# Attention outputs in four quarters of the array, transposed one head at a time, one double step deep, with some distance tables on GpSimd

## The chip, the cores and the metric

The kernel runs on one core of one Trainium2 chip. The metric is the device time of one execution in microseconds. TensorE (PE, with its weight loads PEld), VectorE (DVE), ScalarE (ACT), GpSimd (POOL) and SyncE (SP, which here only issues DMAs) each work through their own list of instructions in order, and meet through semaphores.

## The reference

Attention with a window and a few global keys, then two dense layers. A query sees the keys before it up to `n_local` = 96 back, itself, and the first `n_global` = 8 keys; a slope per head times the distance is taken off the scores.

```
scores = scale * q @ k^T;  scores += -slope[head] * dist;  scores[~keep] = -1e9
a = softmax(scores);  x = (a @ v) as 1536 rows of 512           # 2 batches, 8 heads, 768 tokens, width 64
h = x @ w_in1;  g = max(h, 0) + alpha * min(h, 0);  x = g @ w_out1       # 512 -> 2048 -> 512
h = x @ w_in2;  g = (a0+a1*h+a2*h2+a3*h3) / (1+|b0|*|h|+|b1|*h2+1e-6);  out = g @ w_out2
```

## The kernel before

Tokens are cut into 12 tiles of 128 and 3 blocks of 512 (four tiles). A **double** is one tile and two pairs of heads, so four heads; its two pairs are called p = 0, 1 and the two heads of a pair h = 0, 1. A block has 8 doubles, d = 0 to 7. A tile sees at most 232 keys: 96 before it, 8 global ones, its own 128. For a query in the first half of the tile (a = 0) and one in the second half (a = 1) 168 of them matter: 104 that both halves share and 64 of the half's own. The first tile of a batch has only its own 128 keys ("alone"; two tiles of the 12, so four doubles).

A double goes through these steps: **score** (PE, `score_pair`, 64 rows by 64 columns of the array at a time, into the two banks `ps_w`), **shift** (DVE, distances added and row minimum taken), **exp** (ACT), **norm** (DVE: row sums, reciprocal, and the product with it, written to `prob`), **turn_prob** (PE transposes, then ACT copies to `probT`), **attend** (PE, probabilities times values `vv`), then x_hi (ACT) and x_lo (DVE), which split the result into two float32r parts for the dense layers. In the attend of before a pair's head takes one half of the array's columns; first come 4 matmuls over 104 rows and 128 tokens, then 8 over 64 rows and 64 tokens (`L583` and `L592`). A float32 matmul is run as two passes, so the profile shows 8 and 16.

The attention of block 0 runs by itself at the start (the first stage; functions with `first_` in their names, scores in `ps_y`). That of blocks 1 and 2 is woven into the first dense layer of the block before. `block_events` makes 64 places there: for each of 16 chunks m of 128 hidden units two half-outputs `y` (`L726`, `L728`) and two half-hiddens `h` (`L693`), each half being 6 matmuls of 512 columns. A table sets behind which place a step of a double stands, on each engine's list:

```
at = START + int(d * GAP)                  # START 3, GAP 6.2
score at;  exp at + 1;  norm at + 4;  turn_prob of the two pairs at + 8 and at + 10
attend at START + int((d + 2) * GAP)       # the place of score(d + 2); the last one at + 11
```

On DVE `gate1` (two instructions, `L1156` and `L1158`, after a chunk's `h`) and `split1` (`L1165`, after ACT's `L878`) stand between those steps. Block 2 and the second layer have no attention woven in. GpSimd rounds the weights of the first layer (`rounded1`, `remainder1`); `behind_norm(d)` makes it wait in the first stage for a norm. DMAs are issued by SP in a written order; `load_v` waits until the values of two doubles earlier have been used.

Of the kernel before, what the change touches and what calls it, by code (L numbers as in the profile page):

```python
# [49 lines left out]
FILLS = 5  # L50
# [7 lines left out]
START, GAP = 3, 6.2  # L58
TURNS = 8, 10
# [14 lines left out]
def build_program(nc, qk, vt, reach, w_in1, w_out1, alpha, w_in2, w_out2, ab, out):  # L74
    ctx = ExitStack()
    with ctx:
# [65 lines left out]
        with ExitStack() as first:  # L142
            ident = sb("ident", [P, P], F32, first)
            keys = sb("keys", [P, 2, PAIRS, QK], F32, first)
            vv = sb("vv", [P, 2, HEADS * DH], F32, first)
            prob = sb("prob", [P, 2, 2, 2 * SLOTS], F32, first)
# [22 lines left out]

        ps_o = psum("ps_o", [P, 512])  # L170
# [13 lines left out]
        def first_t(i):  # L184
            return ps_h[:, i % 2]

        def first_place(d):
            return (ps_s if d % 2 else ps_o)[:, 0:2 * P]

        def first_o(d):  # L190
            return first_place(d).rearrange("p (a t) -> p a t", a=2)
# [13 lines left out]

        def turned_width(ab, d):

            return 2 * P if alone(ab, d) else 3 * P
# [34 lines left out]
        dist_ready = sem("dist_ready")  # L243
        scales_ready = sem("scales_ready")
# [78 lines left out]
        for d in range(DOUBLES):  # L323
# [4 lines left out]
            place(at + 4, 4, "norm", d)  # L328
            for p, lag in enumerate(TURNS):
                place(at + lag, lag, "turn_prob", 2 * d + p)  # L330
            place(START + int((d + 2) * GAP) if d < DOUBLES - 1 else at + 11, 12, "attend", d)

        def in_order(place):

            return sorted(placed.get(place, []), key=lambda x: (x[0] // 2 if x[2] == "turn_prob" else x[0], x[1]))
# [77 lines left out]
        def _(sp):  # L413
# [16 lines left out]
            def load_v(u):  # L430
                t, g = divmod(u, 2)
                mine = slice(2 * g * P, (2 * g + 2) * P)
                into, source = (slice(0, 1), slice(2, 3)) if t % TPB == 0 else (slice(0, 2), slice(0, 2))
                if u >= 2:
                    sp.wait_ge(attended, 2 * u - 2)
                sp.dma_start(vv[:, into, mine], vt[t, :, source, mine]).then_inc(v_in[g], 16)
# [68 lines left out]
            def general_path():  # L505
# [5 lines left out]
                with sp.Fori(0, TPB) as qt:  # L511
                    with sp.Fori(0, BATCH) as batch:
                        for pair in range(PAIRS):
# [7 lines left out]
                            values = vt[bass.ds(batch * TPB, TPB), :, 2, pair * P:(pair + 1) * P].rearrange("j p d -> p j d")  # L521
# [18 lines left out]
        def _(pe):  # L540
# [21 lines left out]
            def turn_pair(place, rows, ab, d):  # L562


                if alone(ab, d):
                    for h in range(2):
                        cut = slice(h * P, (h + 1) * P)
                        mm = pe.transpose(place[:, cut], rows[:, cut], ident[:, :])
                    return mm
                pe.transpose(place[0:BOTH, 0:P], rows[:, 0:BOTH], ident[:, :])  # L570
                pe.transpose(place[0:BOTH, P:2 * P], rows[:, SLOTS + EDGE:2 * SLOTS], ident[:, :])  # L571
                return pe.transpose(place[:, 2 * P:3 * P], rows[:, BOTH:SLOTS + EDGE], ident[:, :])  # L572

            def attend_double(place, turned, ab, d):
# [4 lines left out]
                for p in range(2):  # L579
                    for h in range(2):  # L580
                        cols = slice((2 * (pair + p) + h) * DH, (2 * (pair + p) + h + 1) * DH)
                        rows = slice(0, P if alone(ab, d) else BOTH)
                        mm = pe.matmul(place[DH * h:DH * h + DH, p * P:(p + 1) * P], vv[rows, 0, cols],  # L583
                                       turned[p][rows, h * P:(h + 1) * P], start=alone(ab, d) or p == 0, stop=alone(ab, d))
                if alone(ab, d):
                    return mm
                for p in range(2):
                    for a in range(2):
                        for h in range(2):
                            rows, half = slice(EDGE * h, EDGE * h + EDGE), EDGE * a  # L590
                            at = (pair + p) * P + a * DH
                            mm = pe.matmul(place[DH * h:DH * h + DH, p * P + half:p * P + half + EDGE], vv[rows, 1, at:at + DH],  # L592
                                           turned[p][rows, 2 * P + half:2 * P + half + EDGE], start=False, stop=(p == 1 and a == 1))
# [19 lines left out]
            def first_turn_prob(d):  # L613
                if d == 0:
                    pe.wait_ge(zeroed, FILLS)
                for p in range(2):
                    i = 2 * d + p
# [3 lines left out]
                    turn_pair(first_t(i), prob[:, d % 2, p, :], 0, d).then_inc(prob_turned, 1)  # L621

            def first_attend(d):
# [3 lines left out]
                if d >= 2:  # L627
                    pe.wait_ge(x_ready, 2 * d - 2)
                attend_double(first_place(d), [first_probT(2 * d + p) for p in range(2)], 0, d).then_inc(attended, 2)
# [23 lines left out]
            def turn_prob(ab, i):  # L653
                s, p = STEPS * ab + i, i % 2
                if p == 0:
                    pe.wait_ge(prob_ready, s * 2 + 4)
                    pe.wait_ge(x_ready, s)
                else:
                    pe.wait_ge(probT_ready, s)
# [890 lines left out]
```

## Time and profile before

| what | value |
|---|---|
| time, median of 3 runs | 608.09 us (607.95 to 608.82) |
| profiled execution, its own time | 608.54 us |
| its span, first to last instruction | 606.8 us |
| busy, share of span | PE 98%, PEld 79%, DVE 68%, ACT 49%, POOL 48% |
| chain that ended last, by engine | PE 92%, DVE 2%, ACT 1%, POOL 1%, DMA 1% |
| granted TensorE clock, mean | 0.999 |

The span is what the trace covers; the time has 1.7 us more around it. The chain is followed back from the last instruction: 92% of it is PE at work.

### The profile page before, as it was taken

What the parts mean: (1) busy time and instruction counts of PE and PEld (TensorE: products, weight loads), DVE (VectorE), ACT (ScalarE), POOL (GpSimd) and SP (SyncE); (2) the same over time, 40 slices, a digit from 0 to 9 for tenths busy, and PEclk for the clock granted to TensorE, in tenths of its full rate; (3) what the DMA queues carried; (4) which work ended last, traced back from release to release, by engine and by line L of the source; (5) the groups of instructions that cost most, each with busy time, mean ns of one, the idle gap of its engine ahead of it and who ended that gap; (6) DMA issues with size and microseconds to landing.
All of it is one profiled execution on the core that took longest, in us unless ns stands there. A gap on an engine that the chain in (4) does not pass through costs nothing.

```text
span 606.8 us, 9744 instructions
## 1 busy us (share of the span) xinstructions
PE 594.6 (98%) x3479; PEld 480.9 (79%) x3479; DVE 410.9 (68%) x661; ACT 300.2 (49%) x661; POOL 291.4 (48%) x244
## 2 busy tenths in 40 slices
PE   7899999999999999999999999999999999999996
PEld 3678777778778878888888888888888888888884
DVE  7946555545565555464545599888599888599884
ACT  6823343423334343211110677677587766687662
POOL 4598374000000000023444788876488766587672
PEclk9999999999999999999999999999999999999999
DMA  8573351210211000213323200000100000100001
GB/s 281 176 244 121 113 199 48 61 41 0 67 44 60 18 18 19 70 35 105 96 85 97 70 0 1 2 0 2 69 0 0 0 0 0 69 1 1 1 1 71
DMA packets 24989, 34.71 MB, mean 57 GB/s; under 512 B 1904, under 2 KB 16752, under 8 KB 24944
## 3 DMA queue, kind: packets, MB, share of 16 engines
q1 hardware_dynamic: 24656, 33.87, 17.2%
q8 instruction: 26, 0.43, 0.3%
q10 hardware_dynamic: 288, 0.26, 0.1%
q14 instruction: 19, 0.16, 0.1%
HBM read 30.98 MB, written 3.15 MB: 56 GB/s over the span
## 4 chain that ended last, share of the span: by engine, by line
PE 92%; DVE 2%; ACT 1%; POOL 1%; issue 1%; DMA 1%; POOLq 0%; DVEq 0%; ACTq 0%
PE ps_h L693 32%; PE ps_y L726 22%; PE ps_y L728 20%; PE ps_o L693 5%; PE ps_s L693 5%; PE ps_o L583 2%; PE ps_w L547 2%; PE ps_o L592 1%; ACT prob L826 1%; DMA nn_i<-in_reach 1%; PE ps_h L640 1%; PE ps_o L572 1%; PE ps_o L571 1%; PE ps_o L570 1%; DVE prob L1096 0%
## 5 line engine op out<-in xcount | busy, mean ns | idle before, releaser
L693 PE MATMUL ps_h<-xy_hi,win_hi 128*128 128x512 f32 (+1 forms) x280 | 111.6, 399 | 0.3 <-DVE g L1158 0.3
L1360 POOL TENSOR_TENSOR win_lo<-stage,win_hi 128x1024 fp32r<-128x1024 f32 x8 | 19.2, 2406 | 188.0 <-DVE win_hi L1148 188.0
L693 PE MATMUL ps_h<-xy_hi,win_lo 128*128 128x512 f32 (+1 forms) x280 | 109.3, 390 | 0.0
L693 PE MATMUL ps_h<-xy_lo,win_hi 128*128 128x512 f32 (+1 forms) x280 | 109.3, 390 | 0.0
L1367 POOL TENSOR_TENSOR denom<-denom,q_abs 128x512 f32<-128x512 f32 x48 | 62.6, 1304 | 62.6 <-ACT denom L898 62.6
L1172 DVE RECIPROCAL ps_h<-denom 128x512 f32<-128x512 f32 x24 | 80.6, 3360 | 17.1 <-POOL denom L1367 16.6
L878 ACT ACTIVATE g_hi<-g 128x512 fp32r<-128x512 f32 x48 | 30.3, 632 | 103.6 <-PE ps_y L726 61.8
L726 PE MATMUL ps_y<-g_hi,wout_hi 128*128 128x512 f32 x192 | 77.5, 403 | 0.3 <-ACT g_hi L878 0.3
L1156 DVE TENSOR_SCALAR g<-ps_h,alpha_sb 128x512 f32<-128x512 f32 x48 | 36.0, 751 | 60.0 <-PE ps_h L693 56.9
L726 PE MATMUL ps_y<-g_hi,wout_lo 128*128 128x512 f32 x192 | 75.0, 391 | 0.0
L728 PE MATMUL ps_y<-wout_hi,g_hi 128*128 128x512 f32 x192 | 74.8, 390 | 0.0
L728 PE MATMUL ps_y<-wout_lo,g_hi 128*128 128x512 f32 x192 | 74.7, 389 | 0.0
L1165 DVE TENSOR_TENSOR g_lo<-g,g_hi 128x512 fp32r<-128x512 f32 x48 | 36.6, 762 | 49.7 <-ACT g_hi L878 49.5
L1372 POOL TENSOR_TENSOR numer<-numer,p_low 128x512 f32<-128x512 f32 x48 | 62.0, 1292 | 3.8
L1369 POOL TENSOR_TENSOR numer<-numer,h_sq 128x512 f32<-128x512 f32 x48 | 62.1, 1294 | 0.0
L693 PEld LDWEIGHTS ps_h<-xy_hi,win_hi 128*128 128x128 f32 x280 | 52.6, 188 | 11.7 <-issue 0.6
L693 PEld LDWEIGHTS ps_h<-xy_hi,win_lo 128*128 128x128 f32 x280 | 52.6, 188 | 11.2
L693 PEld LDWEIGHTS ps_h<-xy_lo,win_hi 128*128 128x128 f32 x280 | 52.6, 188 | 10.3
L728 PE MATMUL ps_y<-wout_hi,g_lo 128*128 128x512 f32 x192 | 51.8, 390 | 0.2 <-DVE g_lo L1184 0.2
L1172 DVE RECIPROCAL ps_s<-denom 128x512 f32<-128x512 f32 x12 | 40.3, 3360 | 17.0 <-POOL denom L1367 16.7
L726 PE MATMUL ps_y<-g_lo,wout_hi 128*128 128x512 f32 x192 | 51.6, 391 | 0.0
L1172 DVE RECIPROCAL ps_o<-denom 128x512 f32<-128x512 f32 x12 | 40.3, 3360 | 5.9 <-POOL denom L1367 5.4
(161 smaller groups left out, 1156.8 us busy)
## 6 DMA issues: line engine op xcount, KB each, us to landing
keys<-in_qk SPq DMA_DIRECT2D x20, 360.0 KB, 4.3
vv<-in_vt SPq DMA_DIRECT2D x20, 256.0 KB, 3.0
stage<-in_w_in SPq DMA_DIRECT2D x8, 512.0 KB, 3.5
stage<-in_w_out SPq DMA_DIRECT2D x8, 512.0 KB, 3.7
out<-xy_raw SPq DMA_DIRECT2D x11, 256.0 KB, 2.2
xy_raw<-in_w_in SPq DMA_DIRECT2D x4, 512.0 KB, 5.6
xy_raw<-in_w_out SPq DMA_DIRECT2D x4, 512.0 KB, 5.9
xy_raw_lo<-in_w_in SPq DMA_DIRECT2D x4, 512.0 KB, 5.3
```

What stands on the lines that cost most here:

```text
L547: return pe.matmul(place[EDGE * a:EDGE * a + EDGE, h, at:at + keys_cut.stop - keys_cut.start], mine[rows, asked], mine[rows, keys_cut], st ...
L693: mm = pe.matmul(place, w[:, kc, cut], x[:, blk, kc, :], start=(kc == 0 and n == 0), stop=(kc == KC - 1 and n == 2))
L726: mm = pe.matmul(ps_y[:, j, :], w[:, m, cut], g[:, m % 2, :], **flags)
L728: mm = pe.matmul(ps_y[:, j, :], g[:, m % 2, cut], w[:, m, :], **flags)
L878: act.activation(g_hi[:, m % 2, :], g1[:, :], ACT.Copy).then_inc(g_hi_ready, 1)
L1156: dve.tensor_scalar(g1[:, :], ph, 0.0, alpha_sb[:, m:m + 1], ALU.min, ALU.mult).then_inc(neg_part, 1)
L1165: dve.tensor_tensor(g_lo[:, m % 2, :], g1[:, :], g_hi[:, m % 2, :].bitcast(F32), ALU.subtract).then_inc(g_ready, 1)
L1172: dve.reciprocal(ps_h_at(m), denom[:, r, :]).then_inc(inverse_ready, 1)
L1360: pool.tensor_tensor(lo, raw, rounded, ALU.subtract).then_inc(w_ready, 1)
L1367: pool.tensor_tensor(under, under, q_abs[:, :], ALU.add).then_inc(denom_ready, 1)
L1369: pool.tensor_tensor(top, top, h_sq[:, :], ALU.mult).then_inc(numer_high, 1)
L1372: pool.tensor_tensor(top, top, p_low[:, :], ALU.add).then_inc(numer_ready, 1)
```

## The change

- Attend: the 168 keys are cut into three pieces of 56. Pair p uses rows 64p to 64p + 55 of the array and head h half of its columns, so each of the four (p, h) has a quarter of its own. A head takes 1 matmul of 128 tokens (a piece that both halves of the tile share) and 4 of 64 tokens: 20 matmuls, 40 passes, for a double, where 12 and 24 were. The pairs write to different banks.
- `prob` is laid out by head and piece (56 columns of the two pairs side by side, in places of 64), so that a transpose turns one piece of both pairs. There are six transposes for a double as before, now in one go. The host lays the values out in five slabs for each head, and a `load_v` of a tile that is not alone moves 5 * 64 floats for each head and partition where 4 * 64 were.
- Woven steps: norm at + 2, both turns at + 4, attend at the place of score(d + 1) (the last one at + 6), GAP 6.8. Turns and results use `ps_w` too (the result in its columns 384 to 511), so score waits for the copies of the double before, attend waits for x_lo of the double before, and x_hi waits for the next score.
- First stage: results go to one place (`ps_low`), so an attend waits for x_lo of the double before; the last one goes to `ps_y`. DVE makes norm(7) ahead of x_lo(5).
- `later_distances` (six small instructions) moves from DVE to GpSimd, ahead of its first `scale_q`; GpSimd's weight pieces stand elsewhere between the norms.

```diff
-FILLS = 5
+FILLS = 6
+CHUNK, CHUNKS = SLOTS // 3, 3
+SHARED, MIXED, OWN, SLABS = 0, 1, 3, 5
-START, GAP = 3, 6.2
-TURNS = 8, 10
+START, GAP = 3, 6.8
...
-            place(at + 4, 4, "norm", d)
-            for p, lag in enumerate(TURNS):
-                place(at + lag, lag, "turn_prob", 2 * d + p)
-            place(START + int((d + 2) * GAP) if d < DOUBLES - 1 else at + 11, 12, "attend", d)
+            place(at + 2, 2, "norm", d)
+            place(at + 4, 4, "turn_prob", d)
+            place(START + int((d + 1) * GAP) if d < DOUBLES - 1 else at + 6, 6, "attend", d)
...
+            def turn_head(place, h, ab, d):
+                for c in range(chunks(ab, d)):
+                    cut = slice(c * P, (c + 1) * P)
+                    mm = pe.transpose(place[:, cut], prob[:, d % 2, h, cut], ident[:, :])
+                return mm
...
+                def part(p, h, slab, c, tokens, start, stop):
+                    rows = slice(DH * p, DH * p + width(ab, d) // chunks(ab, d))
+                    return pe.matmul(place[DH * h:DH * h + DH, p, tokens], vv[rows, pair // 2, h, slab, :],
+                                     turned[h][rows, c * P + tokens.start:c * P + tokens.stop], start=start, stop=stop)
+                everyone = [(p, h) for p in range(2) for h in range(2)]
...
+                for p, h in everyone:
+                    part(p, h, SHARED, 2 * h, slice(0, P), True, False)
+                for slab, c in ((MIXED, (1, 1)), (OWN, (2, 0))):
+                    for a in range(2):
+                        for p, h in everyone:
+                            mm = part(p, h, slab + a, c[h], slice(EDGE * a, EDGE * a + EDGE), False, slab == OWN and a == 1)
...
             def score(ab, d):
-                pe.wait_ge(prob_ready, s * 2)
+                pe.wait_ge(probT_ready, s)
...
             def attend(ab, d):
...
+                pe.wait_ge(x_ready, s)
+                attend_double(ps_w[:, :, RESULT:], [probT[:, h, :] for h in range(2)], ab, d).then_inc(attended, 2)
...
+                if d < DOUBLES - 1:
+                    act.wait_ge(scored, s + 4)
...
                 for h in range(2):
-                    dve.tensor_tensor(prob[:, d % 2, :, slots(ab, d, h)], ps_w[:, h, 0:2 * n].rearrange("p (a j) -> p a j", a=2),
+                    part = prob_of(ab, d, h)
+                    exps = ps_w[:, h, 0:2 * width(ab, d)].rearrange("q (p c i) -> q p c i", p=2, c=chunks(ab, d))
+                    dve.tensor_tensor(part, exps, rden[:, :, h].unsqueeze(2).unsqueeze(3).to_broadcast(list(part.shape)),
...
-            later_distances()
             for what, d in in_turn((("shift", 0), ("inverse", -1), ("attend", -3), ("norm", -1))):
-                first_steps[what](d)
+                if (what, d) == ("attend", DOUBLES - 3):
+                    first_normalised(DOUBLES - 1)
...
+            later_distances()
             pool.wait_ge(scales_ready, HEADS)
```

TensorE at the third double of a block's woven steps. Before, PE has `h` halves on both sides, attend(0) in two groups, and score(2):

```order
L693 MATMUL ps_h<-xy_hi,win_lo 128x512
L583 MATMUL ps_o<-probT,vv 64x128 x4
L592 MATMUL ps_o<-probT,vv 64x64 x8
L547 MATMUL ps_w<-keys 64x168 x2
L547 MATMUL ps_w<-keys 64x104
L547 MATMUL ps_w<-keys 64x64 x2
```

After the change attend(1) stands in front of score(2), and the six transposes of a double in one row, between whole places (`L559` is score, `L590` attend, `L579` the transposes):

```order
L704 MATMUL ps_h<-xy_hi,win_lo 128x512
L579 MATMUL ps_w<-ident,prob 128x128 x6
L737 MATMUL ps_y<-g_hi,wout_hi 128x512
...
L704 MATMUL ps_h<-xy_hi,win_lo 128x512
L590 MATMUL ps_w<-probT,vv 64x128 x4
L590 MATMUL ps_w<-probT,vv 64x64 x16
L559 MATMUL ps_w<-keys 64x168 x2
L559 MATMUL ps_w<-keys 64x104
```

The attend in front of a score is now that of the double just before it, and has 4 + 16 matmuls for 4 + 8.

VectorE behind shift(2) of the woven steps. Before, a gate1 and a split1 stand between the shift (`negmax` is its last row) and the norm (reduce, reciprocal, product):

```order
L1114 ISA negmax 128x1
L1156 TENSOR_SCALAR g<-ps_h,alpha_sb 128x512
L1158 SCALAR_TENSOR_TENSOR g<-ps_h,g 128x512
L1165 TENSOR_TENSOR g_lo<-g,g_hi 128x512
L1121 TENSOR_REDUCE den<-rowsum 128x4
L1123 RECIPROCAL rden<-den 128x4
L1128 TENSOR_TENSOR prob<-ps_w,rden 128x2x168 x2
```

Now a split1 alone stands there, and the gate1 comes behind the norm:

```order
L1120 ISA negmax 128x1
L1171 TENSOR_TENSOR g_lo<-g,g_hi 128x512
L1127 TENSOR_REDUCE den<-rowsum 128x4
L1129 RECIPROCAL rden<-den 128x4
L1135 TENSOR_TENSOR prob<-ps_w,rden 128x2x3x56 x2
L1162 TENSOR_SCALAR g<-ps_h,alpha_sb 128x512
L1164 SCALAR_TENSOR_TENSOR g<-ps_h,g 128x512
```

The norm has moved two places towards the shift; what stands between depends on the double.

VectorE ahead of the first shift of the first stage. Before, the later tables stand behind the first ones:

```order
L1051 SCALAR_TENSOR_TENSOR dist<-xy_raw_lo,nn 128x8
L1060 TENSOR_TENSOR dist<-xy_raw_lo 128x32
L1060 TENSOR_TENSOR dist<-xy_raw_lo 128x64
L1060 TENSOR_TENSOR dist<-xy_raw_lo 64x64 x2
L1061 TENSOR_SCALAR dist<-xy_raw_lo,nn 128x8
L1062 COPY dist<-dist 128x104
L1081 ISA ps_y,negmax<-dist,ps_y 128x128
```

After it, the first shift (`L1088`) follows the first tables at once, and the six instructions stand on GpSimd's list.

## Rows read from the trace of the kernel before

**Rows 1.** One stretch of the windows: us, busy time of engines (instructions), clock, DMA.

```profile
147.93:260.54 112.61, 112.61 (x829) 90.40 (x828) 60.55 (x159) 39.82 (x124) 0.00 (x0) 1.00 0.13 40
```

**Rows 2.** Timeline of PE, score(1) alone: start us, length us, passes.

```profile
52.22 0.39 PE L726 MATMUL ps_y<-g_hi,wout_lo 128*128 128x512 f32 x1
52.54 0.82 PE L547 MATMUL ps_w<-keys 64*64 64x168 f32 x24
...
53.63 0.40 PE L726 MATMUL ps_y<-g_hi,wout_lo 128*128 128x512 f32 x1
```

**Rows 3.** The same, cut at 52.667 and at 52.906: passes begun by then.

```profile
52.54 0.36 PE L547 MATMUL ps_w<-keys 64*64 64x168 f32 x4
...
52.54 0.64 PE L547 MATMUL ps_w<-keys 64*64 64x168 f32 x15
```

**Rows 4.** Timeline of PE, attend(0) and score(2) together.

```profile
62.10 0.39 PE L693 MATMUL ps_h<-xy_hi,win_lo 128*128 128x512 f32 x1
62.41 0.66 PE L583 MATMUL ps_o<-probT,vv 104*64 104x128 f32 x8
63.00 0.51 PE L592 MATMUL ps_o<-probT,vv 64*64 64x64 f32 x10
...
64.54 0.39 PE L693 MATMUL ps_h<-xy_lo,win_hi 128*128 128x512 f32 x1
```

**Rows 5.** Timeline of PE around attend(6), which stands alone.

```profile
127.53 0.39 PE L693 MATMUL ps_h<-xy_lo,win_hi 128*128 128x512 f32 x1
127.76 0.39 PE L693 MATMUL ps_h<-xy_hi,win_lo 128*128 128x512 f32 x1
...
129.62 0.39 PE L726 MATMUL ps_y<-g_hi,wout_lo 128*128 128x512 f32 x1
```

**Rows 6.** Timeline of ACT behind score(2): x_hi, last exp's accumulator, g_hi.

```profile
63.79 0.38 ACT L870 ACTIVATE xy_hi<-ps_o 128x256 fp32r<-128x256 f32 x1 [2.44 <-PE ps_o L592]
...
66.76 0.21 ACT L856 ACTIVATION_READ_ACCUMULATOR ps_w<-ps_w,negmax 128x1 f32 x1
...
67.98 0.62 ACT L878 ACTIVATE g_hi<-g 128x512 fp32r<-128x512 f32 x1
```

**Rows 7.** Timeline of DVE there: gate1, norm(1), x_lo(0), shift(2), split1, norm(2).

```profile
58.14 0.75 DVE L1156 TENSOR_SCALAR g<-ps_h,alpha_sb 128x512 f32<-128x512 f32 x1 [2.03 <-PE ps_h L693]
...
59.53 0.15 DVE L1121 TENSOR_REDUCE den<-rowsum 128x4 f32<-128x8 f32 x1
...
60.06 0.92 DVE L1128 TENSOR_TENSOR prob<-ps_w,rden 128x336 f32<-128x336 f32 x2
...
64.28 0.42 DVE L1137 TENSOR_TENSOR xy_lo<-ps_o,xy_hi 128x256 fp32r<-128x256 f32 x1 [2.13 <-ACT xy_hi L870]
64.62 0.33 DVE L1114 CUSTOM_DVE_ANT_0 ps_w<-dist,ps_w 128x168 f32<-128x168 bf16 x1
...
65.73 0.14 DVE L1114 DVE_READ_ACCUMULATOR2_ANT negmax<- 128x1 f32 x1
...
68.70 0.69 DVE L1165 TENSOR_TENSOR g_lo<-g,g_hi 128x512 fp32r<-128x512 f32 x1 [1.25 <-ACT g_hi L878]
69.31 0.15 DVE L1121 TENSOR_REDUCE den<-rowsum 128x4 f32<-128x8 f32 x1
```

**Rows 8.** Timeline of the first stage, PE: first scores, first hidden matmul.

```profile
5.77 1.45 PE L553 MATMUL ps_y<-keys 64*128 64x128 f32 x16 [0.47 <-ACT keys L818]
...
32.54 0.50 PE L640 MATMUL ps_h<-xy_hi,win_hi 128*128 128x512 f32 x1
```

**Rows 9.** Timeline of the first stage, DVE: first shift, norm(1).

```profile
7.22 0.29 DVE L1081 CUSTOM_DVE_ANT_0 ps_y<-dist,ps_y 128x128 f32<-128x128 bf16 x1
...
12.36 1.48 DVE L1096 TENSOR_TENSOR prob<-prob,rden 128x256 f32<-128x256 f32 x2
```

**Rows 10.** Timeline of the first stage, ACT: the first exps of doubles 6 and 7.

```profile
23.49 0.41 ACT L826 ACTIVATE prob<-ps_y,negmax 128x168 f32<-128x168 f32 x1
...
26.25 0.41 ACT L826 ACTIVATE prob<-ps_y,negmax 128x168 f32<-128x168 f32 x1
```

More of the change, by code:

```diff
@@ L168, in psum @@
             return stack.enter_context(nc.psum_tensor(name, shape, F32))
+        with ExitStack() as view:
+            ps_low = psum("ps_low", [P, 2, TOK], view)
         ps_o = psum("ps_o", [P, 512])
@@ L588, in attend_double @@
                     for a in range(2):
[L589 to L593, printed above, removed]
+                        for p, h in everyone:
+                            mm = part(p, h, slab + a, c[h], slice(EDGE * a, EDGE * a + EDGE), False, slab == OWN and a == 1)
@@ L615, in first_turn_prob @@
                     pe.wait_ge(zeroed, FILLS)
-                for p in range(2):
-                    i = 2 * d + p
+                for h in range(2):
+                    i = 2 * d + h
                     pe.wait_ge(prob_ready, 2 * i + 2)
@@ L651, in score, with turn_prob @@
                 mm.then_inc(scored, 2)
[L653 to L659, printed above, removed]
-                turn_pair(ps_o, prob[:, i // 2 % 2, p, :], ab, i // 2).then_inc(prob_turned, 1)
+            def turn_prob(ab, d):
+                s, _ = double(ab, d)
+                pe.wait_ge(prob_ready, s * 2 + 4)
+                for h in range(2):
+                    turn_head(ps_w[:, h], h, ab, d).then_inc(prob_turned, 1)
             def attend(ab, d):
@@ L857, in exps, with turn_prob @@
                                        accum_out=rowsum[:, 0, p, h, 0:1]).then_inc(exped, 1)
-            def turn_prob(ab, i):
-                s, p = STEPS * ab + i, i % 2
-                act.wait_ge(prob_turned, s + 1)
-                act.wait_ge(attended, s - p)
-                cut = slice(0, turned_width(ab, i // 2))
-                act.activation(probT[:, p, cut], ps_o[:, cut], ACT.Copy).then_inc(probT_ready, 1)
+            def turn_prob(ab, d):
+                s, _ = double(ab, d)
+                act.wait_ge(attended, s)
+                cut = slice(0, turned_width(ab, d))
+                for h in range(2):
+                    act.wait_ge(prob_turned, s + h + 1)
+                    act.activation(probT[:, h, cut], ps_w[:, h, cut], ACT.Copy).then_inc(probT_ready, 1)
             def attend(ab, d):
@@ L1092, in first_normalised @@
                 dve.wait_ge(rden_ready, 2 * d + 2)
-                n = width(0, d)
-                for p in range(2):
-                    part = prob[:, d % 2, p, 0:2 * n].rearrange("p (h s) -> p h s", h=2)
-                    dve.tensor_tensor(part, part, rden[:, p, :].unsqueeze(2).to_broadcast([P, 2, n]),
+                for h in range(2):
+                    part = prob_of(0, d, h)
+                    dve.tensor_tensor(part, part, rden[:, :, h].unsqueeze(2).unsqueeze(3).to_broadcast(list(part.shape)),
                                       ALU.mult).then_inc(prob_ready, 2)
@@ L1517, with put @@
         qk[t, :, :, KEYS:QK] = q[batch, :, :, tile]
-        vt[t, :, 2] = v[batch, tile]
+        vt[t, :, VALUES:] = v[batch, tile]
+        blocks = vt[t, :, 0:VALUES].reshape(2, DH, PAIRS // 2, 2, SLABS, DH)
+        def put(h, slab, rows):
+            of_heads = rows.reshape(-1, PAIRS // 2, 2, 2, DH)[:, :, :, h]
+            blocks[:, 0:len(rows), :, h, slab] = of_heads.transpose(2, 0, 1, 3)
         if at:
```

131 lines of the change are left out of this document (69 added, 62 removed).

## The prediction, made before the changed kernel ran

> **What bounds the kernel now.** I read the busy time by engine first, then the windows by stage, then the timelines of PE, DVE and ACT around one double. Behind the first stage PE is the bound without exception: while block 2's attention is woven in, it is busy for 112.61 of 112.61 us [rows 1]. So there each microsecond of PE work that goes, and each that PE waits, shows in the time. The first 32.5 us are another stage: PE has little to do, and DVE and ACT hand the doubles to each other until the first hidden matmul at 32.54 [rows 8]; there only their lists count.
>
> **Term 1, PE in the woven steps.** A 512-column matmul follows the next by 0.23 us [rows 5], so a place of six is 1.37 us. With that cadence taken off, a step's price is the time between the plain matmul before it and the second one behind it. Score alone: 53.63 - 0.23 - (52.22 + 0.23) = 0.95 us [rows 2]. Attend and score together: 64.54 - 0.23 - (62.10 + 0.23) = 1.98 [rows 4]; the attend's part is 1.03. Attend alone: 129.62 - 127.76 - 0.46 = 1.40 [rows 5].
>
> How fast can quarters of the array run? The score already uses them: 4 passes had begun by 52.667 and 15 by 52.906 [rows 3], so 11 began within 0.239 us, 22 ns apart, and the first four were under way together. What holds a quarter is its own queue of passes. In the attend of before, four steps of 128 tokens (two heads side by side) and the change to 64 rows take 63.00 - 62.41 = 0.59 us, 0.15 a step; the eight steps of 64 tokens get the rest, 1.03 - 0.59 = 0.44, or 0.055 each [rows 4]. Now each quarter has two passes of 128 and eight of 64: 0.30 + 0.44 = 0.74 us. The attend gets 0.29 us shorter, call it 0.3. It is the fourfold overlap that is not shown for this list of passes (40 in 0.74 us are 18 ns apart, closer than 22 ns); the bounds are 0.7 and, at the mean distance of the score's first 15 passes, (52.906 - 52.54) / 15 = 24.4 ns, 0.98 us [rows 3]. I take 0.74, as the score's dense stretch comes near it.
>
> "TensorE: Matmul & The Clock Gate" of the Trainium skill, in "Wait — 56ns, not 53.3ns?", says that matmuls never start less than about 25 ns apart, however small they are. By that rule 40 passes would last 1.0 us and term 1 would nearly vanish. The trace has 11 starts at 22 ns each [rows 3], so it does not hold strictly here; the case is a rival below.
>
> Doubles: 14 of the 16 woven ones have 168 keys; the two alone ones have four steps of 128 in each quarter where they had four over two halves, no gain. That is 14 x 0.3 = 4.2 us. Besides, in each block one score and one attend that stood alone now stand together: 0.95 + 1.40 - 1.98 = 0.37, twice 0.7. The transposes stay six a double. Term 1: -4.9 us.
>
> **Term 2, waits for a chain that has become short.** A turn is now four places behind its score, 4 x 1.37 = 5.46 us; before it was eight and ten. The chain, from the score's end as zero, with 0.1 us for each hop between engines: x_hi of the double before now waits for this score, 0.1, and x_lo starts 0.49 later (63.79 to 64.28) [rows 6, 7], at 0.56; the shift 0.34 later (64.28 to 64.62), at 0.90; the exps end 2.35 behind the shift's start (66.76 + 0.21 - 64.62), at 3.25; the reduce at 3.35, the norm 0.53 later (59.53 to 60.06) and 0.92 long [rows 7]: 4.80, and PE may turn at 4.9. By itself the chain is 0.56 us ahead of the turn.
>
> But DVE's list has a gate1 (1.39 us, 58.14 to 59.53) and a split1 (0.61 until the next, 68.70 to 69.31) in every four places [rows 7], and what stands ahead of the norm depends on the place modulo four. Scores stand at 3, 9, 16, 23, 30, 37, 43 and 50. Remainder 1 (d = 1, 5): split1 fits into the exps; 0.56 in hand. Remainder 3 (d = 0, 3, 6): gate1 runs from the shift's end (0.90 + 1.25 = 2.15, to 65.73 + 0.14) to 3.54, norm done at 4.99: 0.37 in hand, more at d = 0, which has no x_lo ahead. Remainder 0 (d = 2): split1 needs ACT's g_hi, which stands behind the exps: 3.25 + 0.72 (67.98 to 68.70) + 0.61 + 0.53 + 0.92 + 0.1 = 6.13, **late by 0.67** [rows 6, 7]. Remainder 2 (d = 4, 7): gate1 stands ahead of the norm and waits for the h halves that end two places later: 2.73 + 0.16 (a last pass ends 0.39 after its start, 0.23 of it inside the cadence) + 0.1 + 1.39 + 0.53 + 0.92 + 0.1 = 5.93, **late by 0.47**; for block 1's d = 4, alone and narrower, I take 0.3. PE waits in order, and all dense matmuls are queued behind the turn: 2 x 0.67 + 3 x 0.47 + 0.3 = 3.05. Some of the hops overlap with the end of the instruction before (59.53 begins before gate1's second part is over), so I take 2.9. Bounds: none, if DVE and ACT overlap more, and 5, if GpSimd's weight work meets the g_lo ahead of the norm.
>
> The other new waits are covered: the copies of a turn have 2.7 places until the attend, x_lo of the double before is done ahead of the shift, and each load of values, a quarter longer, has two doubles' time; if one were late, attend and all behind it would wait. gate1 behind the norm at remainder 1 ends at about 6.3, where the next h needs it at 5 places, 6.8.
>
> **Term 3, the first stage.** Tables to GpSimd: the first shift starts at 7.22 [rows 9], while the first double's scores, half of 16 passes in 1.45 us from 5.77 [rows 8], are done at about 6.6: -0.55. norm(1), 1.48 us at 12.36 [rows 9], overlapped GpSimd's weight remainder; that piece now stands behind it, and 0.92 [rows 7], a wider one, bounds its own time: -0.55. Later gains on DVE buy nothing, since ACT's exps come 2.76 us apart (23.49 to 26.25) [rows 10] without a pause. At the end, norm(7) ahead of x_lo(5) brings 0.34 and the shorter attend(6) 0.3; the one of attend(7) is taken by the wait for x_lo(6). Sum -1.75. The single place for results adds a wait for x_lo, but the shorter attend makes up for it; without that it would be -1. GpSimd's six small instructions end ahead of its first scale_q, whose keys land near 7; if they took 2 us longer, score(2) would be late by as much and 1 us would be lost. Bounds -2.5 and -0.5.
>
> **Sum.** -4.9 + 2.9 - 1.75 = -3.75 us. The profiled execution took 608.54 us, 606.8 of it span; it would take 604.8. The median of the runs, 608.09, lies 0.45 below it, so I forecast **604.3 us**.
>
> **The rivals.** (B) No wait at the turns: the chain overlaps by the half microsecond that I miss. Then -6.65, 601.4 us. For it: the lateness is 0.5 to 0.7 us in a chain of 6. Against it: each link is a row. 0.17.
>
> (C) The passes go 24.4 ns apart: an attend takes 0.98 instead of 0.74, 14 x 0.24 = 3.4 and 0.3 in the first stage are lost: 608.0 us, no change. 0.15.
>
> (D) Slower: the norm's new shape, runs of 56 in three pieces, takes longer. At 0.53 us longer the six late turns wait 3.2 more and the four at d = 3 and 6 0.16 each beyond their reserve, 6.7 in all with the 2.9, and the whole gain of 6.65 is gone; at 1.0 us longer the eight with reserves wait too (4 x 0.63 + 4 x 0.44), 13.2 in all, 614.6 us. The nearest row is norm(1), the same operation held up by 0.56. Against it: the amount of data is the same. "Vector Engine (DVE) Microarchitecture Reference" of the Trainium skill, "5.2 Measured stream behaviour on trn2", says that runs of two words or more between hops go at the full rate, so 0.92 as before; no run here shows it, and I hold this case lower for it. 0.08.
>
> (E) The four quarters don't overlap, as two pass through one half of the rows: 8 passes of 128 and 32 of 64 in two lanes, 4 x 0.15 + 16 x 0.055 = 1.48 us, 0.74 longer than I take: 14 x 0.74 lost, 614.7 us. [Rows 3] speak against it. 0.03.
>
> My forecast has 0.5 (its own range 602.8 to 605.6), mixtures on both sides the remaining 0.07. About 0.2%, 1.2 us, is what a measurement of this kernel can tell from no change. Faster by more than that: forecast, B and a little, 0.76; within it, C and mixtures, 0.13; slower, D and E, 0.11. The range runs from 601.0 (B) to 607.9 (just short of C) and leaves out 2 in 10.
>
> **What the profile will show.** Term 1: attend and score together 1.69 us in the same subtraction; 1.94 speaks for C. Term 2: PE waits for the norm at six of sixteen turns, d = 2, 4 and 7 of both blocks, 0.3 to 0.7 us each; none means B, all sixteen means D. The norm's own length stays 0.92. Term 3: first shift near 6.65, first hidden matmul near 30.8. The forecast fails if attends don't get shorter, if the turns wait over a microsecond, or if an engine that I hold covered (copies, values, gate1) is waited for.

## The result, and the profile after

The changed kernel takes 604.42 us (median of 5 runs, 603.29 to 605.30) against 608.82 (607.95 to 609.01) for the kernel before on the same chip: a ratio of 0.9929, interval 0.9918 to 0.9940. That is faster by 0.7%, and 0.1 us from the forecast of 604.3. The profiled executions tell the size better: 608.54 us before, 603.44 after, so -5.1 us, where my sum was -3.75. That the median came out within 0.1 is luck: the sum is 1.35 short, and the forecast took the median to lie 0.45 below the profiled execution, as before, where it lies 1.0 above. (The three runs that lift it, 604.42 to 605.30, have a mean granted clock of 0.996 to 0.998, the other two 0.999.)

Windows of the changed kernel, cut at the first hidden matmul (31.26) and at the first `y` matmul of blocks 0 and 2 (columns as in [rows 1]: us, busy time of PE, PEld, DVE, ACT and POOL with the number of instructions, clock, DMA's share and GB/s):

```profile
0.00:31.26 31.26, 24.91 (x491) 17.40 (x491) 23.10 (x123) 24.00 (x94) 16.20 (x31) 1.00 0.77 246
31.26:37.28 6.02, 5.75 (x24) 4.43 (x25) 1.87 (x3) 0.79 (x3) 5.86 (x6) 1.00 1.04 366
37.28:255.54 218.26, 216.21 (x1816) 174.98 (x1817) 121.53 (x315) 78.50 (x250) 46.15 (x51) 1.00 0.22 71
255.54:601.60 346.06, 340.76 (x1501) 281.28 (x1499) 262.16 (x214) 195.52 (x317) 224.32 (x165) 1.00 0.09 31
```

The same stretches of the kernel before:

```profile
0.00:32.54 32.54, 26.33 (x380) 18.13 (x380) 24.98 (x129) 23.75 (x93) 17.04 (x26) 1.00 0.71 233
38.54:260.54 222.00, 221.75 (x1576) 177.16 (x1577) 121.87 (x315) 79.36 (x249) 44.38 (x50) 1.00 0.20 64
```

The first stage loses 1.28 us and the woven stretch 3.74; nothing else moves by more than 0.2. In the woven stretch PE is now idle for 2.05 us (218.26 - 216.21), before for 0.25: waits are new there. PE's waits in that stretch:

```profile
PE ps_w L579 <- DVE prob L1135: 1.6, 5, 0.4
PE ps_h L704 <- DVE g L1164: 0.3, 1, 0.3
```

Five waits for the norm are listed (the columns are total, number and longest), with the part of each in which PE did nothing at all; the second row, one wait for gate1 of 0.3 near 40.6, was there before too. Attend(0) and score(1) of block 2 on PE's timeline, to set beside [rows 4]:

```profile
158.61 0.39 PE L737 MATMUL ps_y<-g_hi,wout_lo 128*128 128x512 f32 x1
158.93 0.91 PE L590 MATMUL ps_w<-probT,vv 56*64 56x128 f32 x40
159.66 0.77 PE L559 MATMUL ps_w<-keys 64*64 64x104 f32 x24
160.37 0.50 PE L737 MATMUL ps_y<-g_hi,wout_hi 128*128 128x512 f32 x1
160.70 0.39 PE L737 MATMUL ps_y<-g_hi,wout_lo 128*128 128x512 f32 x1
```

With the subtraction of the prediction: 160.70 - 0.23 - (158.61 + 0.23) = 1.63 us for 1.98; all eleven places of this kind have 1.63 to 1.64. The first pass of the attend begins 0.73 us before the first of the score (159.66 - 158.93). The late turn of d = 2 in block 2, on PE, ACT (g_hi) and DVE (split1, norm):

```profile
177.59 0.39 PE L704 MATMUL ps_h<-xy_hi,win_lo 128*128 128x512 f32 x1
178.36 0.88 PE L579 MATMUL ps_w<-ident,prob 128*128 128x128 f32 x6 [0.39 <-DVE prob L1135]
178.99 0.48 PE L737 MATMUL ps_y<-g_hi,wout_hi 128*128 128x512 f32 x1
179.30 0.40 PE L737 MATMUL ps_y<-g_hi,wout_lo 128*128 128x512 f32 x1
```

```profile
175.41 0.21 ACT L870 ACTIVATION_READ_ACCUMULATOR ps_w<-ps_w,negmax 128x1 f32 x1
175.50 0.64 ACT L895 ACTIVATE g_hi<-g 128x512 fp32r<-128x512 f32 x1
```

```profile
174.39 0.14 DVE L1120 DVE_READ_ACCUMULATOR2_ANT negmax<- 128x1 f32 x1
176.25 0.69 DVE L1171 TENSOR_TENSOR g_lo<-g,g_hi 128x512 fp32r<-128x512 f32 x1 [1.71 <-ACT g_hi L895]
176.86 0.15 DVE L1127 TENSOR_REDUCE den<-rowsum 128x4 f32<-128x8 f32 x1
177.11 0.18 DVE L1129 RECIPROCAL rden<-den 128x4 f32<-128x4 f32 x1
177.38 0.92 DVE L1135 TENSOR_TENSOR prob<-ps_w,rden 128x336 f32<-128x336 f32 x2
```

The exps are done at 175.62, but split1 stands ahead of the norm and waits 1.71 us for g_hi, which ACT makes behind the exps; so the norm ends near 178.3 (177.38 + 0.92). The turn costs 179.30 - 0.23 - (177.59 + 0.23) = 1.25 us, where a turn that does not wait costs 0.67: 0.58 of waiting. The same subtraction at all sixteen turns finds a wait at exactly the six that were named: d = 2 by 0.60 and 0.59, d = 4 by 0.32 and 0.49, d = 7 by 0.49 and 0.49, together 2.97 us. The norm's pair takes 0.92 in the new shape too. The first stage, DVE's first shift and norm(1), and PE at its end ([rows 8, 9]):

```profile
6.82 0.30 DVE L1088 CUSTOM_DVE_ANT_0 ps_y<-dist,ps_y 128x128 f32<-128x128 bf16 x1 [0.29 <-PE ps_y L565]
...
12.02 0.90 DVE L1102 TENSOR_TENSOR prob<-prob,rden 128x256 f32<-128x256 f32 x2
```

```profile
31.26 0.50 PE L653 MATMUL ps_h<-xy_hi,win_hi 128*128 128x512 f32 x1 [0.41 <-DVE xy_lo L1109]
```

### The profile page after: what moved, and what is told of

Read it like the earlier page. It is cut to its first block, busy times and chain, and to the rows that moved or that the text cites. A ratio compares the mean times of both kernels' runs of the same rounds, so it can differ in the third digit from the quotient of the medians.

```text
span 601.6 us, 10419 instructions
## 1 busy us (share of the span) xinstructions
PE 587.6 (98%) x3831; PEld 478.1 (79%) x3831; DVE 408.7 (68%) x655; ACT 298.8 (50%) x661; POOL 292.5 (49%) x251
## 3 DMA queue, kind: packets, MB, share of 16 engines
HBM read 32.29 MB, written 3.15 MB: 59 GB/s over the span
## 4 chain that ended last, share of the span: by engine, by line
PE 90%; DVE 5%; issue 2%; ACT 2%; POOL 1%; DVEq 0%; POOLq 0%; ACTq 0%
PE ps_h L704 31%; PE ps_y L739 21%; PE ps_y L737 19%; PE ps_o L704 5%; PE ps_s L704 5%; PE ps_w L579 2%; PE ps_w L590 2%; PE ps_w L559 1%; DVE prob L1135 1%; DVE g L1162 1%; PE ps_s L610 1%; PE ps_h L653 1%; DVE ps_y L1088 1%; DVE prob L1102 1%; ACT ps_w L870 1%
## 5 line engine op out<-in xcount | busy, mean ns | idle before, releaser
L1171 DVE TENSOR_TENSOR g_lo<-g,g_hi 128x512 fp32r<-128x512 f32 x48 | 38.2, 795 | 47.3 <-ACT g_hi L895 47.3
```

The source lines that it names most:

```text
L1171: dve.tensor_tensor(g_lo[:, m % 2, :], g1[:, :], g_hi[:, m % 2, :].bitcast(F32), ALU.subtract).then_inc(g_ready, 1)
```

## The experiments

All are edits of the changed kernel. "Stretch" is the time from the first `y` of block 0 to that of block 2, 218.26 us in the changed kernel and 222.00 before. It repeats far better than the whole time: two kernels below in which no turn waits both have 215.11. Only in `after_again` and `pool_old` it is 0.5 to 0.6 shorter, because the wait for gate1 near its start is missing there; their half in block 2 is that of the changed kernel, 110.6 us.

**Turns one place later (`turn5`).**

```diff
-            place(at + 4, 4, "turn_prob", d)
-            place(START + int((d + 1) * GAP) if d < DOUBLES - 1 else at + 6, 6, "attend", d)
+            place(at + 5, 5, "turn_prob", d)
+            place(START + int((d + 1) * GAP) if d < DOUBLES - 1 else at + 7, 7, "attend", d)
```

> Every woven turn stands one place (six dense matmuls, 1.37 us) further behind its score, at + 5 for + 4, and the last attend of a block at + 7 for + 6; nothing else. Theory (term 2 is PE waiting for the norm at six turns, 2.97 us in all by the trace of the changed kernel, and each is late by under 0.6 us): all six waits go, turns cost 0.68 to 0.78 us, and the time falls by 2.5 to 3.0 us, from 604.4 to about 601.6. Rival 1 (the waits only move on): an attend now has one or two places for the two copies of the turn (0.87 us of ACT and two hops), and ACT's g_hi stands behind these copies; then PE waits at attends or at y halves instead, and the time stays within 1 us of 604.4. Rival 2 (what looks like a wait is the price of the transposes themselves after a score): turns keep their price and the time stays 604.4.

600.6 us (600.2 to 600.91), ratio to before 0.9863 (0.9848 to 0.9878); stretch 215.11. The window of the stretch, and the turn of d = 2 in block 2:

```profile
37.42:252.53 215.11, 214.82 (x1817) 175.47 (x1818) 121.18 (x315) 78.44 (x250) 46.35 (x51) 1.00 0.22 71
```

```profile
177.59 0.40 PE L737 MATMUL ps_y<-g_hi,wout_lo 128*128 128x512 f32 x1
177.82 0.82 PE L579 MATMUL ps_w<-ident,prob 128*128 128x128 f32 x6
178.40 0.48 PE L737 MATMUL ps_y<-g_hi,wout_hi 128*128 128x512 f32 x1
178.72 0.39 PE L737 MATMUL ps_y<-g_hi,wout_lo 128*128 128x512 f32 x1
```

The turn now costs 178.72 - 0.23 - (177.59 + 0.23) = 0.67, and PE is idle for 0.29 us in the stretch. Both rivals fall: no wait came back at an attend or a `y`, and the price was a wait. The waits were worth 218.26 - 215.11 = 3.15 us, a little more than the 2.5 to 3.0 expected.

**Only the late turns (`turn5_late`).**

```diff
-            place(at + 4, 4, "turn_prob", d)
+            lag = 5 if d in (2, 4, 7) else 4
+            place(at + lag, lag, "turn_prob", d)
```

(and the last attend at + 7, as above)

> Only the turns of d = 2, 4 and 7 stand at + 5 (and the last attend at + 7), the other five doubles of a block as in the changed kernel. Theory: these are the only late turns, so the whole gain of moving all of them comes here too, 601.6 us, with no more than 0.1 us of PE's waits for the norm left. Rival: the chain is elastic and other turns become the late ones once PE runs earlier; then less than 2 us is gained, and the trace shows PE waiting at d = 0, 1, 3, 5 or 6.

600.36 us (600.06 to 601.0), ratio 0.9862 (0.9847 to 0.9877); stretch 215.11, with no wait of PE for the norm in it. So the six late turns are the whole of term 2. (The profiled executions, 600.47 and 603.44, differ by that much too; the medians by 4.1, as that of the changed kernel lies above its profiled execution.) These two kernels beat both the kernel before and the changed one.

**The norm ahead of what delayed it (`norm_ahead`), with the changed kernel beside it (`after_again`).**

```diff
-            place(at + 2, 2, "norm", d)
+            place(at + 1, 2, "norm", d)
```

On VectorE this puts the norm ahead of gate1 at d = 4 and 7:

```
-L1162 TENSOR_SCALAR g<-ps_h,alpha_sb 128x512
-L1164 SCALAR_TENSOR_TENSOR g<-ps_h,g 128x512
 L1127 TENSOR_REDUCE den<-rowsum 128x4
 L1129 RECIPROCAL rden<-den 128x4
 L1135 TENSOR_TENSOR prob<-ps_w,rden 128x2x3x56 x2
+L1162 TENSOR_SCALAR g<-ps_h,alpha_sb 128x512
+L1164 SCALAR_TENSOR_TENSOR g<-ps_h,g 128x512
```

> The norm's place is + 1 instead of + 2 and turns stay at + 4. On VectorE's list this changes only the three late doubles of a block: at d = 2 the norm stands ahead of split1, at d = 4 and 7 ahead of gate1; for the other five doubles the list is the same. Theory (term 2: the turns wait because that one instruction group stands between the exps and the norm, 0.5 to 0.6 us late each): all six waits go without a longer lag, the woven stretch falls from 218.26 to 215.1 us as with turns at + 5, and the time by about 3 us. Rival 1 (the delayed gate1 or split1 is waited for in turn): PE waits at h or y halves behind these doubles, 0.5 us or more each, and the stretch stays above 217. Rival 2 (the chain through the exps itself is what is late, gate1 and split1 fit beside it): no change, 218.3.

> The changed kernel once more, on the same chip as the next three, so that their times stand beside it: 603.4 to 604.4 us, woven stretch (first y of block 0 to the first y of block 2) 218.3 us, first hidden matmul between 31.0 and 31.4.

`norm_ahead` takes 601.73 us (601.49 to 603.37) beside 604.08 (603.43 to 604.47) for the changed kernel on the same chip; ratios to before 0.9898 (0.9882 to 0.9913) and 0.9924 (0.9911 to 0.9938). Its stretch is 216.47, against 218.26: 1.79 of the 3.15 us are gained, not all. What is left is at d = 4 and 7. PE at d = 7 of block 2, and DVE there:

```profile
234.58 0.82 PE L579 MATMUL ps_w<-ident,prob 128*128 128x128 f32 x6
235.72 0.50 PE L704 MATMUL ps_h<-xy_hi,win_hi 128*128 128x512 f32 x1 [0.33 <-DVE g L1164]
```

```profile
233.36 0.92 DVE L1135 TENSOR_TENSOR prob<-ps_w,rden 128x336 f32<-128x336 f32 x2
234.20 0.74 DVE L1162 TENSOR_SCALAR g<-ps_h,alpha_sb 128x512 f32<-128x512 f32 x1
234.98 0.69 DVE L1164 SCALAR_TENSOR_TENSOR g<-ps_h,g 128x512 f32<-128x512 f32 x1
```

The turn no longer waits, but the `h` half right behind it waits for gate1, which ends at 235.67. The cause is as the theory says (at d = 2, where split1 gave way, the wait is gone for good), and rival 1 is right about d = 4 and 7, though the stretch fell below its 217: there VectorE has both the norm and a gate1 to make, PE needs both at nearly the same time, and either order makes PE wait. A longer lag is the better cure.

`after_again` shows something else: its first hidden matmul came at 32.63, not at 31.0 to 31.4 as expected; that is taken up at the end.

**Attend's passes quarter by quarter (`by_quarter`).**

```diff
-                for slab, c in ((MIXED, (1, 1)), (OWN, (2, 0))):
-                    for a in range(2):
-                        for p, h in everyone:
+                    for slab, c in ((MIXED, (1, 1)), (OWN, (2, 0))):
+                        for a in range(2):
```

(the loop over `everyone` is outermost; the lone doubles' loops are turned in the same way)

> The same 40 passes of an attend, but issued one quarter of the array after the other (all ten of pair 0 head 0, then all of pair 0 head 1, and so on), where the changed kernel goes round the four quarters. Theory A (the passes are begun in order, and the overlap comes from going round: a quarter's next pass can't begin while its last one streams, and blocks those of the other quarters behind it): an attend with its score costs 1.63 + up to three times the time that one quarter needs for itself, about 0.5 to 0.7 us, so 3 us and more, and the time is 18 us or more above 604.4 (14 doubles, and the first stage). Theory B (each quarter has a queue of its own that is filled ahead, so the order of issue doesn't matter): attend and score together stay at 1.63 to 1.7 us, 604.4.

631.34 us (631.11 to 631.62), ratio 1.0373 (1.0356 to 1.0391); stretch 238.92. Attend and score together cost 3.14 us for 1.63. The passes that had begun by a cut are the counts behind PE busy, first of the changed kernel (attend from 158.93), then of this one (from 174.35):

```profile
158.92:158.96 0.04, 0.03 (x4) 0.03 (x4) 1.00 0.00 0
158.92:159.12 0.20, 0.19 (x8) 0.19 (x12) 1.00 0.00 0
158.92:159.23 0.31, 0.30 (x12) 0.30 (x16) 1.00 0.00 0
158.92:159.29 0.37, 0.36 (x16) 0.36 (x20) 1.00 0.00 0
```

```profile
174.35:174.39 0.04, 0.04 (x1) 0.04 (x1) 1.00 0.00 0
174.35:174.54 0.19, 0.18 (x2) 0.19 (x3) 1.00 0.00 0
174.35:174.65 0.30, 0.29 (x3) 0.30 (x4) 1.00 0.00 0
174.35:174.71 0.36, 0.35 (x4) 0.36 (x5) 1.00 0.00 0
174.35:175.01 0.66, 0.66 (x10) 0.66 (x12) 1.00 0.00 0
```

The changed kernel begins a pass in each of the four quarters within 0.04 us, then waits until the quarters are free, and begins the next four. Issued quarter by quarter, one starts where four did: theory A. The fourfold overlap is bought by the order of issue alone.

**Fewer passes in two quarters (`pair0_only`).**

```diff
-                    part(p, h, SHARED, 2 * h, slice(0, P), True, False)
+                    part(p, h, SHARED, 2 * h, slice(0, P), True, p == 1)
...
-                        for p, h in everyone:
+                        for p, h in everyone[0:2]:
```

(this leaves out a part of the result: pair 1 gets the shared piece of keys alone)

> Leaves out a part of the computation: pair 1 gets only the piece of keys that both halves of a tile share, not its four matmuls of 64 tokens per head. An attend issues 24 passes instead of 40; the quarters of pair 0 keep all of theirs (two passes of 128 tokens and eight of 64). Theory A (what holds an attend is each quarter's own row of passes, 0.74 us in my count): the price of attend and score together stays at 1.63 us, the time at 604.4. Theory B (the passes of all quarters leave one queue at some 17 ns each, 40 in 0.685 us): an attend gets 16 x 17 ns = 0.27 us shorter, 1.36 us with its score, and 14 doubles gain 3.8 us: 600.6.

603.42 us (602.59 to 605.04), ratio 0.9917 (0.9897 to 0.9937); stretch 218.22 for 218.26. Attend and score together 1.61 to 1.62 for 1.63. 16 of 40 passes fewer buy 0.02 us, so it is the row of passes of one quarter that lasts, theory A.

**Attends twice (`attend_twice`).**

```diff
-                attend_double(ps_w[:, :, RESULT:], ..., ab, d).then_inc(attended, 2)
+                for _ in range(2):
+                    mm = attend_double(ps_w[:, :, RESULT:], ..., ab, d)
+                mm.then_inc(attended, 2)
```

> Each woven attend issues its list of matmuls twice, the second time over the first; the first stage is as in the changed kernel. It prices the passes alone, without the change from dense matmuls to 64 rows and back. Theory A (a double's 40 passes take 0.685 us, and the rest of the 1.045 us of an attend that stands alone is the change of shape): 14 x 0.69 plus the two lone doubles (16 passes of 128 tokens, 0.3 to 0.6 us each) = 10.3 us longer, 614.7; attend and score together 2.3 us. Theory B (by my forecast's count, two passes of 128 tokens at 0.15 us and eight at 0.055): 0.74 a double, 615.5. Theory C (passes 24.4 ns apart): 0.98 a double, 618.8. PE would wait for nothing more than before in any of the three.

614.56 us (614.25 to 615.38), ratio 1.0099 (1.0082 to 1.0116); stretch 229.00, 10.74 longer. Attend and score together 2.325 for 1.635, so 40 passes take 0.69 us: theory A. The attends of the lone doubles, four passes of 128 tokens in a quarter, add 0.435 (1.877 for 1.442), 0.109 a pass; that leaves (0.69 - 0.22) / 8 = 0.059 for a pass of 64 tokens.

**Two places for a turn (`turn_split`).**

```diff
-            place(at + 4, 4, "turn_prob", d)
+            for h in range(2):
+                place(at + 4 + h, 4, "turn_prob", 2 * d + h)
```

(a turn is now one head's three transposes, and its copy on ACT)

> The transposes of a double in two places again, three for the first head at + 4 and three for the second at + 5, on PE and on ACT; the same 6 transposes and the same copies. The trace of the changed kernel lacks 0.8 us per 18 steps fewer that no step's own price explains (the plain matmuls behind a step follow at 0.235 to 0.24 us for 0.2275). Theory (each place at which PE leaves the dense matmuls costs some 0.04 us behind it): 16 more places, 0.6 to 0.8 us slower, 605.1. Rival 1 (the places cost nothing, the residue is from elsewhere): 604.4. Rival 2: the second copy comes too late for the attend, waits at attends of 0.3 us or more, 607 or above.

604.79 us (603.84 to 605.51), ratio 0.9936 (0.9922 to 0.9949): by the time alone not to be told from the changed kernel. Its stretch is 219.05, 0.79 longer for 16 more places, 0.05 each: the theory's size. The three transposes themselves cost 0.34 twice, for 0.68 in one go; the rest lies behind them. PE behind one such place:

```profile
59.03 0.48 PE L739 MATMUL ps_y<-g_hi,wout_hi 128*128 128x512 f32 x1
59.34 0.40 PE L739 MATMUL ps_y<-g_hi,wout_lo 128*128 128x512 f32 x1
59.58 1.09 PE L739 MATMUL ps_y<-g_lo,wout_hi 128*128 128x512 f32 x4
```

The third dense matmul follows the second by 0.24, not 0.23; the slowing goes on for a few matmuls, which my subtraction (it ends at the second) does not see.

**The first stage, three parts undone one by one.** Tables back on VectorE (`tables_dve`: `later_distances` ahead of the first shift again), GpSimd's pieces between the norms as before (`pool_old`), the last norm behind x_lo(5) (`norm7_late`):

> The six later distance tables are made by VectorE again, ahead of the first shift, and not by GpSimd; GpSimd's weight pieces stay where the change put them. Theory (term 3 counts the move at 0.55 us of the first stage, and all of it passes on to the first hidden matmul): the first shift starts at 7.2 to 7.4 instead of 6.82, the first hidden matmul 0.4 to 0.55 us later than 31.26, and the time is 604.9. Rival (ACT's exps are the bound of the first stage by then and swallow the start, or GpSimd's earlier scale_q gives it back): the first shift is late as above, but the first hidden matmul stays within 0.15 us of 31.26 and the time at 604.4.

> GpSimd's weight pieces stand between the first stage's norms as in the kernel before, so that a remainder runs while norm(1) does; its distance tables stay. Theory (term 3 counts 0.55 us for norm(1) without that remainder, and the whole first stage moves with it): norm(1) takes 1.4 to 1.5 us instead of 0.90, the norm near 26 us again 1.4 to 1.5, and the first hidden matmul comes 0.5 to 1.1 us later than in the changed kernel, 31.8 to 32.3; time + 0.5 to + 1.1. Rival (ACT's exps, 2.7 us apart, bound the stage, and a slow norm is swallowed): the norms are slow but the first hidden matmul stays within 0.2 us.

> VectorE makes the last norm of the first stage behind x_lo(5) again, not ahead of it. Theory (term 3 counts 0.34 us for it): the first hidden matmul comes 0.3 to 0.4 us later, near 31.6, and the time is 0.3 us longer. Rival (the last turns wait for something else, ACT's copies or the exps): first hidden matmul unchanged within 0.15.

The times, 604.09 (603.57 to 604.89), 603.63 (603.32 to 603.91) and 603.76 us (603.45 to 604.88), with ratios 0.9925, 0.9919 and 0.9920, are all those of the changed kernel. So none of the three losses expected in the time shows there, not even the 0.5 to 1.1 us of `pool_old`, and only the traces can tell, with one execution each. When the first shift can start differs by 0.6 us between executions whose first stage is the same, so I take the time from there to the first hidden matmul:

| kernel | first shift | first hidden | between |
|---|---|---|---|
| before | 7.22 | 32.54 | 25.32 |
| changed | 6.82 | 31.26 | 24.44 |
| turn5, turn5_late, turn_split | 7.25, 6.81, 6.78 | 31.41, 31.25, 30.95 | 24.16, 24.44, 24.17 |
| pair0_only, attend_twice, norm_ahead | 7.04, 6.72, 6.62 | 31.15, 31.24, 30.78 | 24.11, 24.52, 24.16 |
| tables_dve | 7.14 | 31.17 | 24.03 |
| after_again | 6.79 | 32.63 | 25.84 |
| pool_old | 6.75 | 31.95 | 25.20 |
| norm7_late | 7.04 | 32.15 | 25.11 |

Of the traces with the changed first stage four have 24.11 to 24.17. The longer ones have a disturbance each. `after_again` is taken up at the end. In `attend_twice` PE waited 0.93 us for values at 18.11. In the changed kernel's own profiled execution, and in `turn5_late`, PE's passes of attend(4) take 0.3 us longer, for nothing that the trace shows (1.20 in the first row below; attend(3) and attend(5) take 0.91). In `norm7_late` PE stands still in the middle of attend(4) ("issue" means that no release is seen):

```profile
22.97 1.20 PE L590 MATMUL ps_low<-probT,vv 56*64 56x128 f32 x40 [0.20 <-DVE xy_lo L1109]
```

```profile
24.47 0.45 PE L590 MATMUL ps_low<-probT,vv 56*64 56x64 f32 x12 [0.52 <-issue]
```

`tables_dve`: the first hidden matmul comes at 31.17 for 31.26, the rival's outcome by the number, but 31.26 holds the 0.3 of the slow attend(4). The time from the first shift on is only 0.1 shorter than in the four undisturbed traces, so a late first shift is not swallowed behind it. That shift stood at 7.14, with PE's scores from 5.81; in `pool_old`, with the scores from 5.80, it stood at 6.75. So the move to GpSimd looks worth some 0.3 to 0.4 us, from one pair of traces; the times do not show it.

`pool_old`: norm(1) takes 1.48 us again for 0.90, and the stage is 0.7 to 1.1 longer than in the rows from "changed" to `norm_ahead`. For 3.4 us from 15.1 on it ran at the lower clock (below), which is a rival for this number. A score that came ahead of that tells them apart, first in the changed kernel, then here:

```profile
13.76 0.82 PE L559 MATMUL ps_y<-keys 64*64 64x168 f32 x24 [0.35 <-POOL keys L1401]
```

```profile
14.26 0.82 PE L559 MATMUL ps_y<-keys 64*64 64x168 f32 x24 [0.34 <-POOL keys L1401]
```

That is 6.94 us after the first shift, and 7.51, so 0.57 was lost before the clock fell, the theory's 0.55; the rest came behind the fall. The second slow norm, near 26 us (1.49), costs nothing: from attend(5) on the stage is as short as in the undisturbed traces, 5.29 us.

`norm7_late`: 0.6 to 1.0 longer, for 0.34 expected, but the edit acts only behind attend(5), and that attend already began 0.4 to 0.5 late because of the standstill (19.37 us after the first shift, for 18.84 to 18.98 in the rows from "changed" to `norm_ahead`). From attend(5) to the first hidden matmul it is 5.73 us for 5.26 to 5.58 in those rows, so at most 0.15 to 0.47 belongs to the norm, and 0.34 lies between; this run does not settle it.

## Why the prediction was right

**Term 1, PE in the woven steps: right in its mechanism, 2.0 us too small.** Without the waits the stretch is 215.11, so PE's work fell by 222.00 - 215.11 = 6.9 us for the forecast 4.9. Attend and score cost 1.63 for the forecast 1.69: an attend got 0.36 shorter (1.993 to 1.636 without rounding), not 0.3, and 14 of them 5.0, not 4.2. Its working was two passes of 128 at 0.15 and eight of 64 at 0.055, 0.74 in all; `attend_twice` measures 0.109 and 0.059, 0.69. Joining lone steps brought 2 x 0.36, as forecast. Two lines of the term were wrong. "The transposes stay six a double" priced the second turn's place at nothing; by `turn_split` 16 places cost 0.05 each, 0.8 us. And "no gain" for the lone doubles: their attend with a score of 24 passes fell from 1.54 to 1.39, so 0.15 each, 0.3 in both (the other one's 1.44 has a score of 8 passes behind it, which cost 0.05 more before the change too). Together 5.0 + 0.7 + 0.3 + 0.8 = 6.8; 0.1 stays unassigned.

**Rival C (24.4 ns apart) and rival E (no overlap).** 40 passes in 0.69 us are 17 ns apart, closer than C's distance and the 22 ns I argued from, and four starts lie within 0.04 us. What the runs put in the place of one distance is a row for each quarter, 0.059 us for a pass of 64 tokens (`pair0_only`, `attend_twice`). "TensorE: Matmul & The Clock Gate" of the Trainium skill has 25 ns between starts in "Wait — 56ns, not 53.3ns?"; over the array as a whole this does not hold here. E put 0.74 us more on a double, with two lanes; the same passes one after the other cost 1.5 more (`by_quarter`). The changed kernel escapes it by the order in which it issues them.

**Term 2, waits for a chain that has become short: right, place by place.** Six turns, the six named, 2.97 us by the subtraction and 3.15 by taking them away, for 2.9. Lateness of 0.59 and 0.49 for the forecast 0.67 and 0.47. `norm_ahead` shows that it is split1 and gate1 on VectorE's list; `turn5_late` that no other turn waits. Rival B fell with that; its 601.4 would have been too high for the time without waits, 600.4 to 600.6, since term 1 was too small.

**Rival D.** The norm's pair took 0.92 us, as in [rows 7], so the new shape costs nothing. This agrees with "Vector Engine (DVE) Microarchitecture Reference" of the Trainium skill, "5.2 Measured stream behaviour on trn2".

**Term 3, the first stage: -1.28 for -1.75.** From the first shift on the sum is right: the forecast there was 0.55 + 0.34 + 0.3 = 1.2, and the four undisturbed traces have 24.11 to 24.17 for 25.32, so 1.15 to 1.2 less. norm(1) went from 1.48 to 0.90, and `pool_old` loses 0.57 by it. What norm(7) and the shorter attend(6) bring is not measured one by one, and the single result place was not undone by itself. "Tables to GpSimd", -0.55, was too large: the first shift came 0.4 earlier in the profiled execution (7.22 to 6.82), where it waits 0.29 us for PE's scores. The other 0.3 that the profiled execution lacks (24.44 for 24.11 to 24.17) goes with the slow attend(4), whose cause stays open.

**Sum.** -6.9 + 3.15 - 1.28 = -5.0, against -5.1 in the profiles. Term 1 forecast 2.0 too little gain, term 2 0.25 too little waiting, term 3 0.5 too much gain. So the terms are right in kind, and the sum is 1.35 off.

Three slips of the working change nothing in this. x_lo starts at 0.1 + 0.49 = 0.59, not 0.56, so d = 2 was late by 0.70. Between 15 starts lie 14 distances, so C's would be 26 ns. And "C and mixtures, 0.13" is less than the 0.15 of C alone. What the prediction held covered and was not are the values in the first stage (last section).

## What to carry to other kernels

A chain's slack is found by writing down what stands between its links on each in-order list, place by place; the sums of a few rows found the six late turns out of sixteen, and one place more of lag for those was worth 3.15 us. Small matmuls in quarters of the array are priced by the row of one quarter, if they are issued round the quarters; each place at which PE leaves its dense matmuls costs another 0.05 us, so steps should share places. A stage that starts when loads land should be compared from its first work on, not from the start of the span, and one trace of it should be searched for standstills before a difference is put down to an edit.

## What the runs showed of the hardware

- Passes in different quarters begin with almost nothing between them (four within 0.04 us), while the next pass of the same quarter follows after 0.059 us for 64 tokens and 0.109 for 128. PE takes passes in the order of issue: with the four quarters in turn 40 passes last 0.69 us, quarter by quarter 0.69 + 1.5 = 2.2.
- Each place at which PE leaves its dense matmuls costs 0.05 us (16 more places, 0.79 us in `turn_split`).
- In two of the twelve traces after the change, the granted clock fell to its lower level, 1.2 GHz, for a few us of the first stage. In `after_again` PE had waited 0.68 and 1.29 us for values to land, at 17.93 and 24.10; the second wait, and the windows behind it (columns as above):

```profile
24.10 0.91 PE L590 MATMUL ps_low<-probT,vv 56*64 56x128 f32 x40 [1.29 <-DMA vv<-in_vt]
```

```profile
24.00:26.00 2.00, 1.72 (x46) 1.44 (x46) 1.43 (x10) 1.18 (x5) 1.03 (x1) 1.00 0.82 251
26.00:27.00 1.00, 0.49 (x12) 0.49 (x16) 0.88 (x3) 1.00 (x5) 0.00 (x0) 0.80 0.75 182
27.00:30.00 3.00, 2.91 (x44) 2.42 (x37) 1.60 (x5) 2.33 (x9) 0.37 (x1) 0.50 0.39 114
```

  The twelve transposes that fell into it took 2.73 us. The late values and the clock together made the first hidden matmul 1.2 to 1.9 us later than in the other traces of the same stage (32.63). In `pool_old` PE had waited 1.11 us for the slow norm(1) before the fall. That the waits brought the fall on is not shown: in `attend_twice` PE waited 0.93 us for values at 18.11, in the kernel before 1.01 us for an exp at 9.42, and both kept the full clock.
- Values can be waited for, which I had held covered. In five of the twelve traces (`norm_ahead`, `after_again`, `by_quarter`, `attend_twice`, `turn_split`) PE waits for values in the first stage, 0.31 to 1.29 us; in the trace before it never does. In the woven stretch it does so in none.
